# Key transposes moved behind the output's transposes, the state's product one tiled group later, the input reload behind the key transposes

### What is the reference?

```python
def _attn_ref(q, k, v, alpha):            # 4 x 8 heads, 768 positions, 48 wide
    state = np.zeros((B, H, D, D))
    for t in range(S):
        state = alpha[:, :, t, :, None] * state + np.einsum('bhd,bhe->bhde', k[:, :, t], v[:, :, t])
        y[:, :, t] = np.einsum('bhd,bhde->bhe', q[:, :, t], state)

def _moe_ref(x, w_gate, w_val, w_out):    # 3072 tokens, 384 -> 1536 -> 384
    return (1 / (1 + np.exp(-(x @ w_gate))) * (x @ w_val)) @ w_out

def _moe2_ref(x, p, w1, w2):              # 4 experts, 384 -> 1024 -> 384, p normalized
    for e in range(E):
        out += p[:, e:e + 1] * (np.maximum(x @ w1[e], 0) @ w2[e])
```

### Which lines change?

The key transposes (TRK) of a step go from one group behind level 5 to the slot of the output's transposes (TRX), right behind them and ahead of that slot's level. GpSimd's products for the next step, which were called at TRK, keep their old slot under a name of their own (NEARP). The state's product (STATE) goes from the slot of the next level 3 to that of level 4. The reload of a step's inputs now also waits until the key transposes of two steps before are done. The slots of a first tile are spaced differently: two groups from one to the next, where the later tiles have 3, 2, 3 and 2.

```diff
--- before.py
+++ after.py
@@ -74,15 +74,17 @@
 assert C == 2 << LEVELS
 
 LVL, TRK, YOUT, STATE, TRX = "level", "transpose k", "y", "state", "transpose y"
-PREP, SCALE = "prepare", "scale"
+PREP, SCALE, NEARP = "prepare", "scale", "near products"
+BESIDE = (PREP, SCALE, NEARP)
 AHEAD = 3
 ATT_GROUPS = 30
+GROUPS1 = 3 * FC1
 
 
 def attention_slots(first_tile):
 
 
-    slots = [[] for _ in range(ATT_GROUPS + 3)]
+    slots = [[] for _ in range(GROUPS1)]
     lead = AHEAD if first_tile else 0
 
     def at(n):
@@ -103,7 +105,8 @@
             if level == 0:
                 slots[at(n - 1)].append((PREP, j, 0))
             if level == LEVELS - 1:
-                slots[at(n) + 1].append((TRK, j, 0))
+                slots[at(n) + 1].append((NEARP, j, 0))
+                slots[at(n + 2)].insert(0, (TRK, j, 0))
             if level == LEVELS:
                 slots[at(n) + 2].insert(0, (TRX, j, 0))
         for j in range(STEPS_T):
@@ -111,15 +114,15 @@
             if level == LEVELS:
                 tasks.append((SCALE, j, 0))
         slots[at(n)] += tasks
-    for n in range(LEVELS - AHEAD + 1, 4 * STEPS_T, 4):
-        slots[at(n)].append((STATE, (n + AHEAD - LEVELS - 1) // 4, 0))
-    slots[at(4 * STEPS_T - 1) + 2].append((STATE, STEPS_T - 1, 0))
+    for n in range(LEVELS - AHEAD + 2, 4 * STEPS_T, 4):
+        slots[at(n)].append((STATE, (n + AHEAD - LEVELS - 2) // 4, 0))
+    slots[at(4 * STEPS_T) + 2].append((STATE, STEPS_T - 1, 0))
     return slots
 
 
 SLOTS = attention_slots(False)
 FIRST_SLOTS = attention_slots(True)
-SEQUENCE = [task for slot in SLOTS for task in slot if task[0] not in (PREP, SCALE)]
+SEQUENCE = [task for slot in SLOTS for task in slot if task[0] not in BESIDE]
 ATT_BANKS = 3
 
 
@@ -139,7 +142,7 @@
 
 FIRST_KEPT = {(LVL, 0, 5): (0, 5), (LVL, 2, 3): (1, 4), (LVL, 2, 4): (1, 5)}
 assert len(LEAD) == ATT_BANKS and len(SEQUENCE) % ATT_BANKS == 0
-assert [task for slot in FIRST_SLOTS for task in slot if task[0] not in (PREP, SCALE)][AHEAD:] == SEQUENCE
+assert [task for slot in FIRST_SLOTS for task in slot if task[0] not in BESIDE][AHEAD:] == SEQUENCE
 
 
 def is_first(i, sc):
@@ -629,6 +632,7 @@
                     sp.wait_ge(at_clear, 1)
                 if not is_first(i, sc):
                     wait_count(sp, y_done, per_step(i, sc - 2, 1, 1))
+                    wait_count(sp, trk_done, per_state(i, sc - 2, int(in_use(TRK, sc - 2))))
                     sp.wait_ge(y_near_ready, per_step(i, sc - 2, 1, 1))
                 at = qka[CHUNKS * i + sc] if isinstance(i, int) else qka[bass.ds(i * CHUNKS + sc, 1)].rearrange("o r c -> (o r) c")
                 sp.dma_start(KQA[p][0:R], at.rearrange("r (s a t) -> r s a t", s=3, t=C)).then_inc(step_in[p], 16)
@@ -734,7 +738,7 @@
             def task(i, base, kind, j, level):
                 sc = base + j
                 p, chunk = buffer_of(i, sc), sc % CHUNKS
-                if kind in (PREP, SCALE) or not in_use(kind, sc) or not exists(i, sc):
+                if kind in BESIDE or not in_use(kind, sc) or not exists(i, sc):
                     return
                 bank = PS[:, att_bank0 + bank_of((kind, j, level), base), :]
                 before = before_in_bank(i, (kind, j, level), base)
@@ -974,7 +978,7 @@
                 p = buffer_of(i, sc)
                 if not in_use(kind, sc) or not exists(i, sc):
                     return
-                if kind in (PREP, SCALE):
+                if kind in BESIDE:
                     return
                 bank = PS[:, att_bank0 + bank_of((kind, j, level), base), :]
                 if kind == LVL and level >= MASKED and not kept_by_dve(i, sc, level):
@@ -1317,7 +1321,7 @@
                     if not (isinstance(i, int) and CHUNKS * i + sc == STEPS_T):
                         near_sums(i, sc - 1)
                     return
-                if not in_use(kind, sc) or not exists(i, sc):
+                if kind == NEARP or not in_use(kind, sc) or not exists(i, sc):
                     return
                 bank = PS[:, att_bank0 + bank_of((kind, j, level), base), :]
                 if kind == LVL:
@@ -1607,7 +1611,7 @@
                     return
                 if base and kind == LVL and level == 4:
                     near_terms(i, sc)
-                if base and kind == TRK and not last_step(i, sc):
+                if kind == NEARP and not last_step(i, sc):
                     near_products(i, sc + 1)
                 if kind == PREP and not decays_by_dve(i, sc):
                     decays(i, sc)
```

### What does the profiler show before the change?

The page is one execution under the profiler, slowest core; times in us unless marked ns, Lnnn a source line. Parts: engine busy times, 40 slices in busy tenths (PEclk is TensorE's granted clock), DMA queues, the critical chain, the costliest instruction groups (busy, mean ns, idle before and its releaser), DMA issues.

```text
span 1360.0 us, 33183 instructions
## 1 busy us (share of the span) xinstructions
PE 1342.0 (99%) x12834; PEld 1240.8 (91%) x12834; DVE 851.2 (63%) x1362; ACT 738.2 (54%) x1502; POOL 961.7 (71%) x925
## 2 busy tenths in 40 slices
PE   7999999999999999999999999999999999999999
PEld 6899999999999999998999999999989999999998
DVE  8886646565665655245666666657665666666666
ACT  6655545464555545346555565555656555555552
POOL 6775546454555557388898989887987777877772
PEclk9999999999999999999999999999999999999999
DMA  9431312222131221002101010101030101011001
GB/s 332 126 113 57 113 57 94 75 88 82 57 112 57 92 73 41 13 13 70 36 26 45 24 47 23 47 23 46 24 116 24 47 24 47 23 37 33 23 12 70
DMA packets 42424, 83.72 MB, mean 62 GB/s; under 512 B 5824, under 2 KB 31168, under 8 KB 42304
## 3 DMA queue, kind: packets, MB, share of 16 engines
q1 hardware_dynamic: 42304, 82.01, 18.8%
HBM read 77.28 MB, written 4.72 MB: 60 GB/s over the span
## 4 chain that ended last, share of the span: by engine, by line
PE 92%; DVE 4%; issue 1%; ACT 1%; DMA 1%; POOL 0%; SPq 0%; POOLq 0%; DVEq 0%; ACTq 0%
PE PS L926 29%; PE PS L915 24%; PE PS L821 21%; PE PS L831 11%; PE PS L755 2%; PE PS L788 1%; PE PS L784 1%; DVE KQ L1251 1%; PE PS L767 1%; DMA KQ<-in_qka 1%; PE PS L772 1%; PE PS L802 1%; PE PS L797 0%; PE PS L759 0%; ACT QX L1021 0%
## 5 line engine op out<-in xcount | busy, mean ns | idle before, releaser
L1534 DVE SCALAR_TENSOR_TENSOR acc<-PS,prob,acc 128x384 f32<-128x384 f32 x360 | 221.9, 616 | 208.9 <-PE PS L926 208.9
L1021 ACT ACTIVATE QX<-KQ 48x256 f32<-48x256 f32 x288 | 120.8, 420 | 105.3 <-DVE KQ L1251 89.3
L1153 ACT ACTIVATE mixed<-PS 128x512 f32<-128x512 f32 x192 | 112.5, 588 | 89.8 <-PE PS L915 89.1
L1251 DVE TENSOR_TENSOR KQ<-KQ,TOT 112x512 f32<-112x512 f32 (+1 forms) x126 | 124.5, 1010 | 36.2 <-PE PS L767 20.2
L1376 DVE TENSOR_TENSOR hid<-PS,hid 128x384 f32<-128x384 f32 x96 | 53.2, 554 | 120.4 <-PE PS L821 111.8
L1181 ACT ACTIVATE mixed<-mixed 128x512 f32<-128x512 f32 x192 | 118.3, 616 | 0.0
L1618 POOL TENSOR_TENSOR hs1l<-hid,hs1h 128x384 fp32r<-128x384 f32 x48 | 57.6, 1200 | 69.8 <-ACT hs1h L1040 69.7
L1618 POOL TENSOR_TENSOR hs0l<-hid,hs0h 128x384 fp32r<-128x384 f32 x48 | 56.1, 1168 | 70.6 <-ACT hs0h L1040 70.6
L1180 ACT ACTIVATE H_1h<-mixed 128x512 fp32r<-128x512 f32 x32 | 20.3, 634 | 131.0 <-DVE mixed L1508 131.0
L1036 ACT ACTIVATE hid<-PS 128x384 f32<-128x384 f32 x96 | 47.1, 491 | 59.2 <-PE PS L821 54.1
L1585 POOL TENSOR_TENSOR row<-row 128x384 f32<-128x384 f32 x24 | 24.8, 1034 | 76.4 <-DMA V<-in_v 76.4
(11 more groups left out here) (536 smaller groups left out, 4998.0 us busy)
## 6 DMA issues: line engine op xcount, KB each, us to landing
row<-in_rows SPq DMA_DIRECT2D x24, 768.0 KB, 4.4
KQ<-in_qka SPq DMA_DIRECT2D x24, 672.0 KB, 4.7
rawA<-in_w SPq DMA_DIRECT2D x32, 384.0 KB, 3.0
rawB<-in_w SPq DMA_DIRECT2D x32, 384.0 KB, 3.2
V<-in_v SPq DMA_DIRECT2D x24, 384.0 KB, 4.8
out_y<-acc SPq DMA_DIRECT2D x24, 192.0 KB, 2.4
raw<-in_w_gate SPq DMA_DIRECT2D x3, 768.0 KB, 14.5
raw<-in_w_val SPq DMA_DIRECT2D x3, 768.0 KB, 12.4
```

The source lines that it names most:

```text
L1021: done = nc.scalar.activation(QX[p][rows, :, g, :].rearrange("d a (n t) -> d a n t", t=2 << level), right, ACT.Copy)
L1153: nc.scalar.activation(mixed[:, COPIED[g], :], PS[:, hidden_banks[HIDDEN[g]], :], ACT.Copy).then_inc(copied, 1)
L1251: dve.tensor_tensor(x, x, y, ALU.mult).then_inc(kq_ready[p], 1)
L1534: dve.scalar_tensor_tensor(out=to, in0=result, scalar=weight, in1=to, op0=ALU.mult, op1=ALU.add).then_inc(acc_ready, 1)
```

### How long did it take before?

| what | before |
|---|---|
| time, median of 3 runs | 1362.23 us (1361.93 to 1363.17) |
| span of the profiled execution | 1360.0 us |
| TensorE matmul (PE) busy | 1342.0 us, 99% |
| VectorE (DVE) busy | 851.2 us, 63% |
| ScalarE (ACT) busy | 738.2 us, 54% |
| GpSimd (POOL) busy | 961.7 us, 71% |
| granted TensorE clock | 1.000 |
| PE's share of the chain that ended last | 92% |

### What was expected?

The prediction took TensorE, busy for 99% of the span, to bound the kernel, and summed 1362.2 + 21 (later tiles' waits) + 7.5 (first tile's) - 0.5 (moves) = 1390 us, range 1377 to 1402, with chance 0.95 for slower.

### Did it help?

New time over old: 1.0247, so slower.

| what | before | after |
|---|---|---|
| time, median | 1362.08 us (1361.4 to 1363.17, 4 runs) | 1395.07 us (1391.46 to 1403.56, 4 runs) |
| ratio, 95% interval | | 1.0247 (1.0213 to 1.0281) |
| span of the profiled execution | 1360.0 us | 1389.7 us (that run: 1391.46 us) |
| granted TensorE clock, run by run | 1.000 (profiled) | 0.998, 0.993, 0.987, 0.995 |
| PE busy | 1342.0 us, 99% | 1346.6 us, 97% |

The kernel became 33 us slower. The profiled execution is one of the timed ones, 1391.46 us with a span of 1389.7 us: in every run whose span is on record the time is 1.6 to 2.0 us above it, so this difference does not come from comparing different executions. The page of the kernel after shows where to look: the chain of work that ended last now runs through the loads of KQ.

The account below looks back on a forecast made before the run.

Parts of the forecast that it names:

- The chain of one step: Later-tile reload: issued at 291.6 us, there at 296.3, level 0 at 298.8 instead of 296.97, a wait of 1.8 us.
- VectorE's late gated values: Behind the late reload in a step: VectorE, in order, gives them late, making the wait 1.9 us in all.
- Which steps: Waits for level 0 on two steps of three, less the ones at the end: 11 later steps, two in the first tile.
- The first tile: Two steps with two groups instead of three in between, 2.1 us less: each waits about 3.8 us, 7.5 us together.
- The moves: Key transposes and state's product in their new slots: a few hundredths of a microsecond back per step, 0.5 us in the sum.
- The strongest way to the other side: Reload before level 0: four microseconds of delay all slack, about 1361.5 us; chances 0.02 for faster, 0.03 for the same.

### Why was the prediction right, and where its terms were off?

The main cause of the measured outcome: the reload of a step's inputs, freed only by the key transposes, lands too late for level 0, and TensorE, which bounds the kernel, stands idle for it. With nothing but such a later wait added to the kernel before, it took 1407.1 us; with the state's product moved as in the change and the key transposes just ahead of the output product, where they free the reload as early as before, it took 1359.6 us; the change took 1395.1 us. In the trace after, the idle time in front of the levels' matmuls is 30.2 us, before it was 5.9 us, and 25.2 us of it is thirteen waits for this load. Level 0 here is the first of the six levels through which an attention step goes; the levels' matmuls read the loaded inputs.

The prediction was 1390 us, in a range of 1377 to 1402 us; 1395.1 us lies in it. Point by point:

- The chain of one step. It was put together as end of the key transposes, issue, a landing of 4.7 us, 2.5 us on VectorE and ScalarE, which gave a wait of 1.8 us, or 1.9 with VectorE's late gated values. The eleven later waits were 1.77 us of idle time on average, 19.5 us, or 21.5 us from start to start, against 21 forecast. In one of them the load took 4.74 us and level 0 came 314.86 - 312.24 = 2.6 us after VectorE's first operation on it. The gated values cost no wait in the trace after; six waits of 0.63 us for them appeared only in the kernel with nothing but the later wait, where the state's product stays in its old slot. For a load issued from GpSimd the Trainium skill (DMA: Bandwidth & Descriptors, "Anatomy of one DMA — SWDGE (gpsimd) path") gives a fixed 2.0 us and bytes over 436 GB/s; for these 672 KB that makes an estimate of 3.6 us. The loads here are issued from SyncE and go through a hardware queue, and their median in the trace is 4.7 us, so the estimate does not carry over to them; the measurement decides.
- Which steps. The forecast had two steps of three wait, fewer at the end, thirteen in all. In the trace after, level 0 waits 1.5 us or more at these thirteen, and nowhere else longer than 0.8 us.
- The first tile, where only two dense groups lie between the output's transposes and level 0 instead of three, was given 3.8 us for each of two steps, 7.5 us together. In the profiled run they were 2.4 and 3.3 us, in another execution 3.0 and 3.9 us. This is right in kind, and somewhat too long: the missing group was put at 2.1 us, a third of the way from the output's transposes to level 0, but that way also holds attention work. From the output's transposes to the matmuls in front of level 0 the trace after has 6.1 us in a later tile and 4.5 us in the step of the 3.3 us, so the group is 1.6 us.
- The moves were given half a microsecond of gain. With the reload as early as before, the kernel with the state's product moved and the key transposes just ahead of the output product took 1359.6 us against 1362.2, a gain of 2.6 us. As far as this stands for the place that the change gives the key transposes, which was not run by itself, this term was mis-sized.
- The missing term was the clock. The sum held each wait at its own length. But behind some of them TensorE runs at half clock for a while: two dense groups took 4.91 us instead of 3.32. Filling the waits with matmuls of no use, which moves no load and starts no level sooner, brought the clock back to 1.000 and the time from 1395.1 to 1390.0 us, so this term is about 5.1 us. It goes with the spread too: runs of the kernel after lie up to 12 us apart and those of the kernel before within 3, and the longer the run, the lower its mean clock, 1391.5 us at 0.998 and 1403.6 us at 0.987. The Trainium skill (TensorE: Matmul & The Clock Gate, "Terms") puts the penalty at the throttled time times the share of the clock that is lost. By that rule, with the clocks 0.92, 0.50 and 0.72 of three 2 us stretches, the first loss is an estimate of 2 x (0.08 + 0.50 + 0.28) = 1.7 us; the trace agrees, with 4.91 - 3.32 = 1.6 us.

The terms as measured: 1362.2 - 2.6 for the moves + 5.1 for the clock leaves 30.3 us for the waits, where 28.5 had been forecast. The thirteen waits of the profiled run are 25.2 us of these as idle time and 27.6 us from start to start. Two waits of 0.4 and 0.5 us for GpSimd's low halves add 0.9 us, and some 2 us are not itemised.

The strongest way to the other side, that the loads are early enough or TensorE late enough for the delay to be slack, had the right mechanism and the wrong size. There was slack: with the key transposes one group behind the output product, half of the delay, the kernel took 1367.7 us, and most of its loads were hidden. The full delay went beyond it.

### What carries over to other kernels?

Before a load is tied to a later event, measure from that event to the first use of the data, with the landing and every engine in between, and compare it with the time in which the bounding engine gets there: up to the slack the delay is free, beyond it each microsecond counts, once for every load so placed. Where the sum leaves no margin, late loads cost even if the median one does not. Work may move and the load stay early: here the kernel gains 2.6 us when the state's product goes later and the key transposes stand just ahead of the output product, where they free the reload as soon as before.

### What did the runs show of the hardware that had not been expected?

TensorE's granted clock fell from 1.00 to 0.50 behind idle times of 3.34 and of 1.63 us, but not behind others of 1.7 to 2.4 us in the same execution. The wait of 1.63 us is 1.61 us in another execution of the same kernel, and there the clock did not fall; the mean clocks of that kernel's runs were 0.987 to 0.998. A wait that recurs is therefore worth more than its length, by an amount that differs from run to run: here 5 us on 28. In the kernel with half the delay, loads of the same 672 KB, with no other input load issued in the 5 us before, took 4.3 to 6.2 us to land in one execution.
